# First pair loaded once and doubled in SBUF by DVE; POOL's order in the first pair changed, in an attention + MoE + MLP kernel

## The chip, the cores and the metric

The kernel runs on one core of one Trainium2 chip. The metric is the device time of one execution in microseconds (us). Six engines appear in the rows: PE (matrix engine; PEld is its weight loads), DVE, ACT and POOL (vector, scalar and general engines), and SP, which here only issues DMAs. ACTq and SPq are the DMA issues of ACT and SP.

## The reference

```python
# attention: q, k, v are (4, 8, 576, 64) f32, tau = 0.02
scores = (q @ k.T) / 8
thresh = max(scores, -1) - tau
attn = softmax(where(scores >= thresh, scores, -1e9))
x = (attn @ v) as (2304, 512)
# top-1 mixture of 8 experts, 512 -> 1024 -> 512, relu, weighted by the gate
# MLP 512 -> 2048 -> 512 with g = h - tanh(h)
```

The change lies in the attention, nearly all of it in what happens before the first of 16 pairs of heads can be scored, and during that pair.

## The kernel before, in words

The program is written by hand as one instruction stream per engine, with semaphores between them. The order on each engine is the order of the calls in its block. There is no scheduler.

**Attention.** The 32 heads are 16 pairs (`PAIRS`), p = 0 to 15; a is the head in the pair. A pair has 576 rows: four blocks of 128 (`JT`) and a tail of 64 (`HALF`). It is worked off in nine units (`UNITS`), n = 9p to 9p + 8, each one 128-row block of one head against all 576 keys; the ninth is both tails. Per unit: PE computes `scores(n)` (L906), DVE takes the negated row maximum (`row_max`, L1226), ACT the exponential (`exponent`, L1579), POOL the threshold from the maximum (`threshold`, L698), DVE masks the exponentials with it (`mask`, L1234), PE transposes the result (`turn`, `turn_tail`, L920, L928), ACT copies it out of PSUM, PE multiplies by v (`weigh`, L942). The score banks are three deep: `scores(n)` waits for `mask(n - 3)`.

**High and low parts.** q and k are used in float32 as a rounded high part and a rest: two matmuls in place of one. The layout that PE reads (`q_dup`, `k_hl`) has d on 64 partitions twice over, once for the high and once for the low part.

**Pairs 1 to 15** are prepared while the pair before is worked off: `load_qk(p)` on SP, `turn_raw` and `turn_ends` on PE (L883, L859), `copy_raw` and `copy_ends` on ACT, then `split_q(p, a)` and `split_k(p, a)` on POOL (two instructions each: L677 and L679, L689 and L691), then one DMA each on SP to the other 64 partitions (`spread_q`, `spread_k`, L516, L521). `scores(9p)` waits for the DMAs of head 0, `scores(9p + 1)` for those of head 1.

**Pair 0** has a way of its own, without those DMAs. Its rows are loaded twice side by side by the loads themselves: `twice` reads each row of 64 values with a broadcast dimension of 2, so that `first_in` holds (row, row) and one transpose gives both copies of d on 128 partitions. SP issues, for a = 0 and then a = 1, q of head a (L546) and the tails of q and k (L548); ACT issues tau and then k of both heads (L1617, L1619). PE transposes in the order q0, k0, tails 0, q1, k1, tails 1 (`turn_first`, L865, `turn_first_ends`, L871), each waiting for its own DMA; four transposes of `ident` follow (`keep_warm`, L876), then `scores(0)` and `scores(1)`. ACT writes the high parts (`high_first(a)`, L1547 to L1554), DVE the low parts (`split_first(a)`, L1296 to L1307, four instructions). `scores(a)` of pair 0 waits for all four of `split_first(a)`.

**POOL in a pair** makes the nine thresholds, the four splits for the next pair, the divisors of this pair (`divisors`, L703), and in pairs 1 to 8 two pieces of the split of the experts' weights. What stands in this order:

```python
threshold(n + 2)
split_q(p + 1, 0); split_q(p + 1, 1)
threshold(n + 3); threshold(n + 4)
threshold(n + 5); split_k(p + 1, 0); threshold(n + 6); split_k(p + 1, 1)
threshold(n + 7); threshold(n + 8); divisors(p, 0, JT)
```

DVE takes its work in the order of L1313 to L1354: among it `row_max(n + 4)`, `mask(n + 3)`, `mask(n + 4)`, `row_max(n + 5)`, `row_max(n + 6)`, `mask(n + 5)`, and after `mask(n + 6)` the reciprocals of POOL's divisors (L1240), before `mask(n + 7)`. After the attention follow routing, experts and MLP, which wait for the attention's end by semaphores and hold no fixed times.

Of the kernel before, what the change touches and what calls it, by code (L numbers as in the profile page):

```python
# [14 lines left out]
P = 128  # L15


def attention_moe_mlp(nc, q, k, v, tau, w_gate, w1, w2, w_in, w_out, out):
    B, H, S, D = q.shape
# [5 lines left out]
    JT = S // P  # L25
    HALF = S - JT * P
# [52 lines left out]
    q_pairs = q.rearrange("b (g two) s d -> (b g) two s d", two=2)  # L79
    k_pairs = k.rearrange("b (g two) s d -> (b g) two s d", two=2)  # L80
    v_pairs = v.rearrange("b (g two) s d -> (b g) two s d", two=2)

    with ExitStack() as ctx:
# [3 lines left out]
        def sem(name):  # L87
            return ctx.enter_context(nc.semaphore(name))
# [155 lines left out]
        k_landed = [sem(f"k_landed{i}") for i in range(2)]  # L244
        first_head = [[sem(f"first_{x}{a}") for a in range(2)] for x in "qk"]
        first_tails = [sem(f"first_tails{a}") for a in range(2)]
        first_trans = [sem(f"first_trans{a}") for a in range(2)]
        first_high = [sem(f"first_high{a}") for a in range(2)]
        first_low = [sem(f"first_low{a}") for a in range(2)]
# [14 lines left out]
        thr_ready = sem("thr_ready")  # L264
# [82 lines left out]
        def full_rows(pairs, p):  # L347

            return pairs[bass.ds(p, 1), :, 0:JT * P, :].rearrange("o h (p j) d -> p (o h) (j d)", j=JT)

        def tail_rows(pairs, p):
            return pairs[bass.ds(p, 1), :, JT * P:S, :].rearrange("o h p d -> p (o h) d")
# [31 lines left out]

            return 2 * P - HALF if p // HP % 2 else 2 * P

        def twice(pairs, a):

            return full_rows(pairs, 0)[:, a, :].rearrange("p (j d) -> p j d", j=JT).unsqueeze(2).to_broadcast([P, JT, 2, D])

        def first_bank(x, a):
            return ps[:, (4, 5, 6, 7)[2 * a + x], :]
# [97 lines left out]
        def _(sp):  # L490
# [52 lines left out]

            kept = x_tokens.rearrange("(t p) d -> p t d", p=P)
            for a in range(2):
                sp.dma_start(first_in[:, 2 * a, :, :, :], twice(q_pairs, a)).then_inc(first_head[0][a], 16)  # L546
                for x, src in enumerate((q_pairs, k_pairs)):
                    sp.dma_start(first_ends[x * HALF:(x + 1) * HALF, a, :, :],  # L548
                                 tail_rows(src, 0)[:, a, :].unsqueeze(1).to_broadcast([HALF, 2, D])
                                 ).then_inc(first_tails[a], 16)  # L550
            load_qk(1)
            load_v(0)
# [73 lines left out]
        def _(pool):  # L626
# [68 lines left out]
            def threshold(n):  # L695
                b = n % 4
                pool.wait_ge(nmax_ready, n + 1)
                pool.tensor_scalar(thresh[:, b:b + 1], neg_max[:, b:b + 1], -1.0, minus_tau[:, 0:1], ALU.mult, ALU.add  # L698
                                   ).then_inc(thr_ready, 1)
# [57 lines left out]
            for p in range(PAIRS + 1):  # L757
                n = UNITS * p
                now, more = p < PAIRS, p + 1 < PAIRS
                if p >= 1:  # L760
                    divisors(p - 1, JT, 2 * JT)
                    divisors(p - 1, 2 * JT, UNITS)
                if now:
                    threshold(n)
                if p >= 1:
                    divide_tail(p - 1)
                if not now:
                    continue
                threshold(n + 1)
                threshold(n + 2)  # L770
                if more:
                    pool.wait_ge(thr_ready, n + 3)
                    split_q(p + 1, 0)
                    split_q(p + 1, 1)
                threshold(n + 3)
                threshold(n + 4)
                if p >= 1 and piece < EARLY_PIECES:
                    split_piece(piece)
                    piece += 1
                threshold(n + 5)  # L780
                if more:
                    pool.wait_ge(thr_ready, n + 6)
                    split_k(p + 1, 0)
                threshold(n + 6)
                if more:
                    pool.wait_ge(thr_ready, n + 7)
                    split_k(p + 1, 1)
                threshold(n + 7)
                threshold(n + 8)
                divisors(p, 0, JT)  # L790
                if p >= 1 and piece < EARLY_PIECES:
                    split_piece(piece)
                    piece += 1
# [60 lines left out]
        def _(pe):  # L854
# [5 lines left out]
                             ).then_inc(raw_trans, 1)  # L860

            def turn_first(x, a):
                pe.wait_ge(first_head[x][a], 16)
                for j in range(JT):
                    mm = pe.transpose(first_bank(x, a)[:, j * P:(j + 1) * P],  # L865
                                      first_in[:, 2 * a + x, j, :, :].rearrange("p w d -> p (w d)"), ident[:, :])
                mm.then_inc(first_trans[a], 1)

            def turn_first_ends(a):
                pe.wait_ge(first_tails[a], 32)  # L870
                pe.transpose(ps[:, 2 + a, 0:P], first_ends[:, a, :, :].rearrange("p w d -> p (w d)"), ident[:, :]  # L871
                             ).then_inc(first_trans[a], 1)

# [344 lines left out]
        def _(dve):  # L1218
# [88 lines left out]
                dve.tensor_tensor(k_ends, first_end(1, a)[o, :].unsqueeze(1).to_broadcast([HALF, 2, HALF]),  # L1307
                                  k_ends.bitcast(F32), ALU.subtract).then_inc(first_low[a], 1)

            for a in range(2):  # L1310
                split_first(a)
            dve.wait_ge(act_loaded, 1)
            for p in range(PAIRS + 1):  # L1313
                n = UNITS * p
# [229 lines left out]
        def _(act):  # L1544
# [71 lines left out]

            act.dma_start(tau_in[:, :], tau.rearrange("(o a) -> o a", o=1).to_broadcast([P, 1])).then_inc(s_tau, 16)  # L1617
            for a in range(2):
                act.dma_start(first_in[:, 2 * a + 1, :, :, :], twice(k_pairs, a)).then_inc(first_head[1][a], 16)  # L1619
            act.wait_ge(s_ident, 1)  # L1620
            act.activation(rec[:, 0:1], ident[:, 0:1], ACT.Exp).then_inc(act_loaded, 1)
            act.wait_ge(act_loaded, 1)
# [198 lines left out]
```

## Time and profile before

| | |
|---|---|
| median of 3 runs | 1090.57 us (1089.77 to 1091.09) |
| profiled execution: its time, its span | 1086.2 us, 1084.1 us |
| PE busy, share of the span | 1042.3 us, 96% |
| POOL | 785.4 us, 72% |
| DVE | 673.7 us, 62% |
| ACT | 469.0 us, 43% |
| DMA queues q1 (SP), q10 (ACT), share of 16 engines | 27.3%, 3.8% |

The profile comes from one execution, 4.4 us below the median of the timed ones; its times are compared with its own span. Spans count from the first instruction. A chain of waits is followed back from the last instruction to what released each step; a row of it is a stretch of time that decided the end. In a timeline the time in brackets is the idle time of that engine ahead of the instruction and what ended it. PE is nearly always busy, so what the start of the kernel costs shows only in a view that is cut to the start.

### The profile page before, as it was taken

The page shows a single profiled execution, that of the slowest core. Times are in us where ns is not written, and L with a number is a line of the kernel's source. Part 1 is how long each engine was busy: PE and PEld are TensorE (multiplying, and loading weights), DVE is VectorE, ACT ScalarE, POOL GpSimd, SP SyncE. Part 2 cuts the span into 40 slices and gives each one's busy share as a digit, 9 for nine tenths or more (in the row PEclk, how much of TensorE's full clock was granted, in tenths as well). Part 3 has the DMA queues.
Part 4 walks back from the last instruction along what each step waited for, and adds up shares of the span by engine and source line. Part 5 has one row for each costly group of instructions (what it writes and reads, how often), then busy time and mean ns, then how long its engine had stood idle before and what let it go on. Part 6 is the DMA issues. An engine that isn't in the chain of part 4 may idle for free.

```text
span 1084.1 us, 18472 instructions
## 1 busy us (share of the span) xinstructions
PE 1042.3 (96%) x5928; PEld 869.4 (80%) x5929; DVE 673.7 (62%) x1396; ACT 469.0 (43%) x945; POOL 785.4 (72%) x794
## 2 busy tenths in 40 slices
PE   6999999999995989999999999999999999999997
PEld 5767767777774778888888888999999999999995
DVE  5777777777786132322234226997777777777775
ACT  5777777777763122222222224433343333333332
POOL 4788888666632867967899803888878778787885
PEclk9999999999998999999999999999999999999999
DMA  6464575554532555635564521010000100000000
GB/s 120 112 173 127 149 207 119 159 133 110 152 113 68 201 193 178 209 126 194 179 214 171 210 79 58 1 31 10 20 30 27 33 10 21 30 20 11 11 20 29
DMA packets 100487, 110.01 MB, mean 101 GB/s; under 512 B 64896, under 2 KB 64896, under 8 KB 99904
## 3 DMA queue, kind: packets, MB, share of 16 engines
q1 hardware_dynamic: 88160, 85.73, 27.3%
q10 hardware_dynamic: 9136, 13.15, 3.8%
q0 software_dynamic: 3120, 10.24, 2.5%
q8 instruction: 38, 0.62, 0.3%
q14 instruction: 33, 0.27, 0.1%
HBM read 68.01 MB, written 27.32 MB: 88 GB/s over the span
## 4 chain that ended last, share of the span: by engine, by line
PE 78%; POOL 11%; issue 5%; DVE 3%; ACT 2%; DMA 1%; POOLq 0%; SPq 0%; ACTq 0%; DVEq 0%
PE ps L1150 19%; PE ps L1165 18%; PE ps L1131 12%; PE ps L1109 11%; PE ps L942 4%; PE ps L906 4%; PE ps L920 4%; POOL k_low L691 2%; PE ps L1119 2%; POOL q_dup L679 2%; POOL x_sorted L796 2%; POOL thresh L698 1%; POOL k_hl L689 1%; PE ps L928 1%; PE ps L969 1%
## 5 line engine op out<-in xcount | busy, mean ns | idle before, releaser
L835 POOL TENSOR_SCALAR x_sb<-h_sq 128x384 f32<-128x384 f32 x96 | 148.6, 1548 | 8.1
L1131 PE MATMUL ps<-ring,hT 128*128 x600 | 144.6, 397 | 3.6 <-POOL ring L652 3.4
L1109 PE MATMUL ps<-ring,xT 128*128 x600 | 142.6, 393 | 1.0 <-DVE xT L1441 0.8
L644 POOL TENSOR_TENSOR ring<-x_sb,ring 128x2048 fp32r<-128x2048 f32 x30 | 138.1, 4604 | 2.5
L1234 DVE SCALAR_TENSOR_TENSOR probs<-ps,thresh,probs 128x576 f32<-128x576 f32 x144 | 115.4, 811 | 38.5 <-ACT probs L1579 25.0
L1131 PEld LDWEIGHTS ps<-ring,hT 128*128 128x128 f32 x600 | 111.9, 190 | 26.8 <-issue 4.2
L832 POOL TENSOR_SCALAR poly<-h_sq 128x384 f32<-128x384 f32 x96 | 58.8, 613 | 99.5 <-ACT h_sq L1729 92.0
L1109 PEld LDWEIGHTS ps<-ring,xT 128*128 128x128 f32 x600 | 110.8, 188 | 23.2 <-issue 1.4
L906 PE MATMUL ps<-k_hl,q_dup 128*128 128x288 f32 (+1 forms) x640 | 117.3, 314 | 1.2 <-DVE probs L1234 1.1
L1226 DVE TENSOR_REDUCE neg_max<-ps 128x1 f32<-128x576 f32 x144 | 106.6, 749 | 13.4 <-PE ps L906 13.1
L834 POOL TENSOR_TENSOR poly<-poly,h_sq 128x384 f32<-128x384 f32 x96 | 104.6, 1089 | 8.0
L1150 PE MATMUL ps<-x2T_odd,ring 128*128 128x384 f32 x576 | 108.8, 337 | 0.0
L1165 PE MATMUL ps<-ring,gT_odd 128*128 128x512 f32 x432 | 108.1, 394 | 0.6 <-DVE gT_odd L1441 0.6
L1165 PE MATMUL ps<-ring,gT_even 128*128 128x512 f32 x432 | 108.6, 395 | 0.0
L1150 PE MATMUL ps<-x2T_even,ring 128*128 128x384 f32 x576 | 108.6, 337 | 0.0
L1579 ACT ACTIVATE probs<-ps,neg_max 128x576 f32<-128x576 f32 x144 | 104.8, 740 | 6.0 <-DVE neg_max L1226 5.0
L1150 PEld LDWEIGHTS ps<-x2T_odd,ring 128*128 128x128 f32 x576 | 102.4, 188 | 4.2
L1150 PEld LDWEIGHTS ps<-x2T_even,ring 128*128 128x128 f32 x576 | 102.3, 188 | 3.9
L1729 ACT ACTIVATE h_sq<-ps 128x384 f32<-128x384 f32 x96 | 47.0, 490 | 118.7 <-PE ps L1150 114.1
L1702 ACT ACTIVATE hT<-ps 128x512 fp32r<-128x512 f32 x50 | 27.2, 598 | 164.3 <-DVE y_sb L1465 157.6
L1492 DVE SCALAR_TENSOR_TENSOR poly<-poly,h_sq 128x384 f32<-128x384 f32 x96 | 55.0, 573 | 68.0 <-POOL poly L834 68.0
L920 PE MATMUL ps<-ident,probs 128*128 128x128 f32 x576 | 89.7, 278 | 5.3 <-ACT pT_b L1605 2.6
(186 smaller groups left out, 1806.8 us busy)
## 6 DMA issues: line engine op xcount, KB each, us to landing
x_sb<-in_moe_w_dram SPq DMA_DIRECT2D x26, 1024.0 KB, 6.1
q_dup<-q_dup SPq DMA_DIRECT2D x30, 288.0 KB, 3.9
y_ranked<-y_sb ACTq DMA_DIRECT2D x25, 256.5 KB, 3.6
x_sorted<-y_sb SPq DMA_DIRECT2D x12, 514.0 KB, 5.3
xs<-x_sorted ACTq DMA_DIRECT2D x22, 257.0 KB, 2.8
k_hl<-k_low SPq DMA_DIRECT2D x30, 160.0 KB, 2.4
v_in<-in_v_dram SPq DMA_DIRECT2D x32, 128.0 KB, 2.6
raw_early<-in_moe_w_dram SPq DMA_DIRECT2D x16, 256.0 KB, 3.7
```

Source lines behind the costliest of these rows:

```text
L644: pool.tensor_tensor(ring[:, low:low + CHUNK], raw, ring[:, high:high + CHUNK].bitcast(F32), ALU.subtract).then_inc(w_ready, 1)
L834: pool.tensor_tensor(poly[:, b, :], poly[:, b, :], h_sq[:, b, :], ALU.mult).then_inc(poly_ready, 1)
L835: pool.tensor_scalar(is_large[:, b, :], h_sq[:, b, :], T_SQ, None, ALU.is_ge).then_inc(large_ready, 1)
L906: mm = pe.matmul(scores_of(n)[0:rows, c, :], q_dup[s][:, a, f, cols], k_hl[s][:, a, k0 + c * CH:k0 + (c + 1) * CH], start=(f == 0), stop=( ...
L920: mm = pe.transpose(turn_place(n)[:, j * P:(j + 1) * P], probs_of(n)[:, k0 + j * P:k0 + (j + 1) * P], ident[:, :])
L1109: mm = pe.matmul(psS[:, 0, n, :], xT[:, px, c * P:(c + 1) * P], ring[:, bass.ds(lo + (pw * SLOT + c * F + n * 512), 512)], start=(c == 0 a ...
L1131: mm = pe.matmul(psO[:, 0, :], hT[:, px, c * P:(c + 1) * P], ring[:, bass.ds(lo + (pw * SLOT + DC * F + c * DM), DM)], start=(c == 0 and p ...
L1150: mm = pe.matmul(hid(b), ring[:, at:at + P], x2T[g % 2][:, px, c, :], start=(c == 0 and px + pw == 0), stop=(c == DC - 1 and pw == 1))
L1165: mm = pe.matmul(out_bank(j), gT[b % 2][:, px, j * P:(j + 1) * P], ring[:, at:at + DM], start=(b == 0 and px + pw == 0), stop=(b == NB - 1 ...
L1226: dve.tensor_reduce(neg_max[:, n % 4:n % 4 + 1], scores_of(n), AX.XY, ALU.max, negate=True).then_inc(nmax_ready, 1)
L1234: dve.scalar_tensor_tensor(out=by_halves(probs_of(n)), in0=scores_of(n), scalar=thresh[:, b:b + 1], in1=by_halves(probs_of(n)), op0=ALU.is ...
L1579: act.activation(by_halves(probs_of(n)), scores_of(n), ACT.Exp, bias=neg_max[:, n % 4:n % 4 + 1]).then_inc(exp_ready, 1)
```

## The change

Two things. First: the loads of pair 0 bring each row once, into the first of the two places (`[..., 0, :]`), and DVE copies it to the second (`twice_rows`, `twice_ends`), six copies in SBUF; PE's transposes wait for DVE (`first_twice`) and not for the DMA. DVE issues them in the order q0, k0, tails 0, q1, k1, then `split_first(0)`, tails 1, `split_first(1)`. Second: on POOL, in pair 0 only, thresholds 3 and 4 stand ahead of the second q split, and threshold 6 ahead of the first k split. All later pairs keep their order.

```diff
-        def twice(pairs, a):
-            return full_rows(pairs, 0)[:, a, :].rearrange("p (j d) -> p j d", j=JT).unsqueeze(2).to_broadcast([P, JT, 2, D])
+        def first_rows_of(pairs, a):
+            return full_rows(pairs, 0)[:, a, :].rearrange("p (j d) -> p j d", j=JT)
...
-                sp.dma_start(first_in[:, 2 * a, :, :, :], twice(q_pairs, a)).then_inc(first_head[0][a], 16)
+                sp.dma_start(first_in[:, 2 * a, :, 0, :], first_rows_of(q_pairs, a)).then_inc(first_head[0][a], 16)
                 for x, src in enumerate((q_pairs, k_pairs)):
-                    sp.dma_start(first_ends[x * HALF:(x + 1) * HALF, a, :, :],
-                                 tail_rows(src, 0)[:, a, :].unsqueeze(1).to_broadcast([HALF, 2, D])
+                    sp.dma_start(first_ends[x * HALF:(x + 1) * HALF, a, 0, :], tail_rows(src, 0)[:, a, :]
                                  ).then_inc(first_tails[a], 16)
...
                     split_q(p + 1, 0)
+                if p == 0:
+                    threshold(n + 3)
+                    threshold(n + 4)
+                    pool.wait_ge(thr_ready, n + 5)
+                if more:
                     split_q(p + 1, 1)
-                threshold(n + 3)
-                threshold(n + 4)
+                if p > 0:
+                    threshold(n + 3)
+                    threshold(n + 4)
...
                 threshold(n + 5)
+                if p == 0:
+                    threshold(n + 6)
                 if more:
                     pool.wait_ge(thr_ready, n + 6)
                     split_k(p + 1, 0)
-                threshold(n + 6)
+                if p > 0:
+                    threshold(n + 6)
...
             def turn_first(x, a):
-                pe.wait_ge(first_head[x][a], 16)
+                pe.wait_ge(first_twice[a], x + 1)
...
             def turn_first_ends(a):
-                pe.wait_ge(first_tails[a], 32)
+                pe.wait_ge(first_twice[a], 3)
...
-            for a in range(2):
-                split_first(a)
+            def twice_rows(x, a):
+                dve.wait_ge(first_head[x][a], 16)
+                dve.tensor_copy(first_in[:, 2 * a + x, :, 1, :], first_in[:, 2 * a + x, :, 0, :]).then_inc(first_twice[a], 1)
+
+            def twice_ends(a):
+                dve.wait_ge(first_tails[a], 32)
+                dve.tensor_copy(first_ends[:, a, 1, :], first_ends[:, a, 0, :]).then_inc(first_twice[a], 1)
+
+            twice_rows(0, 0)
+            twice_rows(1, 0)
+            twice_ends(0)
+            twice_rows(0, 1)
+            twice_rows(1, 1)
+            split_first(0)
+            twice_ends(1)
+            split_first(1)
...
-                act.dma_start(first_in[:, 2 * a + 1, :, :, :], twice(k_pairs, a)).then_inc(first_head[1][a], 16)
+                act.dma_start(first_in[:, 2 * a + 1, :, 0, :], first_rows_of(k_pairs, a)).then_inc(first_head[1][a], 16)
```

DVE at the start of the program, as changed; `first_q0` and the like are the loads' semaphores, `first_high0` is ACT's high part of head 0:

```order
L1321 COPY pT_a<-pT_a 128x4x64 [waits first_q0,s_tau_ready]
L1321 COPY pT_a<-pT_a 128x4x64 [waits first_k0]
L1325 COPY pT_a<-pT_a 128x64 [waits first_tails0]
L1321 COPY pT_a<-pT_a 128x4x64 [waits first_q1]
L1321 COPY pT_a<-pT_a 128x4x64 [waits first_k1]
L1305 SCALAR_TENSOR_TENSOR q_dup<-ps,q_scale,q_dup 128x512 [waits first_high0]
L1310 TENSOR_TENSOR k_hl<-ps,k_hl 64x512 [waits first_high0]
L1312 SCALAR_TENSOR_TENSOR q_dup<-ps,q_scale,q_dup 128x64 [waits first_high0]
L1316 TENSOR_TENSOR k_hl<-ps,k_hl 64x2x64
L1325 COPY pT_a<-pT_a 128x64 [waits first_tails1]
L1305 SCALAR_TENSOR_TENSOR q_dup<-ps,q_scale,q_dup 128x512 [waits first_high1]
```

Before, the first of the eight `split_first` instructions stood directly behind tau; now five copies stand ahead of it, and one between the two groups of four.

POOL in pair 0 from threshold 2 on, before (L698 is a threshold, L677 and L679 a q split, L689 and L691 a k split):

```order
L677 TENSOR_SCALAR q_dup<-q_raw 64x576 [waits raw_copied,thr_ready]
L679 TENSOR_TENSOR q_dup<-q_raw,q_dup 64x576 [waits q_high]
L677 TENSOR_SCALAR q_dup<-q_raw 64x576 [waits raw_copied,q_split]
L679 TENSOR_TENSOR q_dup<-q_raw,q_dup 64x576 [waits q_high]
L698 TENSOR_SCALAR thresh<-neg_max,minus_tau 128x1 [waits nmax_ready,q_split]
L698 TENSOR_SCALAR thresh<-neg_max,minus_tau 128x1 [waits nmax_ready] x2
L689 TENSOR_SCALAR k_hl<-k_raw 64x640 [waits raw_copied,thr_ready]
L691 TENSOR_TENSOR k_low<-k_raw,k_hl 64x640 [waits k_high]
L698 TENSOR_SCALAR thresh<-neg_max,minus_tau 128x1 [waits nmax_ready,k_split]
L689 TENSOR_SCALAR k_hl<-k_raw 64x640 [waits raw_copied,thr_ready]
```

The same place as changed:

```order
L677 TENSOR_SCALAR q_dup<-q_raw 64x576 [waits raw_copied,thr_ready]
L679 TENSOR_TENSOR q_dup<-q_raw,q_dup 64x576 [waits q_high]
L698 TENSOR_SCALAR thresh<-neg_max,minus_tau 128x1 [waits nmax_ready,q_split]
L698 TENSOR_SCALAR thresh<-neg_max,minus_tau 128x1 [waits nmax_ready]
L677 TENSOR_SCALAR q_dup<-q_raw 64x576 [waits raw_copied,thr_ready]
L679 TENSOR_TENSOR q_dup<-q_raw,q_dup 64x576 [waits q_high]
L698 TENSOR_SCALAR thresh<-neg_max,minus_tau 128x1 [waits nmax_ready,q_split]
L698 TENSOR_SCALAR thresh<-neg_max,minus_tau 128x1 [waits nmax_ready]
L689 TENSOR_SCALAR k_hl<-k_raw 64x640 [waits raw_copied,thr_ready]
L691 TENSOR_TENSOR k_low<-k_raw,k_hl 64x640 [waits k_high]
L689 TENSOR_SCALAR k_hl<-k_raw 64x640 [waits raw_copied,thr_ready,k_split]
```

Thresholds 3 and 4 now stand between the two q splits, and both k splits follow each other with no threshold between them.

## Rows read from the trace of the kernel before

**Rows 1.** Chain of waits, first 62 us: start us, us, what

```profile
2.94 6.22 DMA pT_a<-in_q_dram
...
9.20 1.97 PE ps L865 x8
11.38 0.85 PE ps L876 x4
12.24 2.07 PE ps L906 x8
...
25.75 1.32 PE ps L906 x8
```

**Rows 2.** Timeline of the start: start us, us, engine, line, what [idle before]

```profile
3.85 0.15 DVE L1221 TENSOR_SCALAR q_scale<-tau_in 128x1 f32<-128x1 f32 x1 [3.85 <-DMA tau_in<-in_tau_dram]
...
5.05 2.34 PE L865 MATMUL ps<-ident,pT_a 128*128 128x128 f32 x8 [2.26 <-DMA pT_a<-in_q_dram]
...
6.29 0.69 ACT L1547 ACTIVATE q_dup<-ps,q_scale 128x512 fp32r<-128x512 f32 x1 [2.13 <-PE ps L865]
...
7.10 0.75 DVE L1296 SCALAR_TENSOR_TENSOR q_dup<-ps,q_scale,q_dup 128x512 fp32r<-128x512 f32 x1 [3.03 <-ACT q_dup L1547]
...
11.08 0.75 DVE L1296 SCALAR_TENSOR_TENSOR q_dup<-ps,q_scale,q_dup 128x512 fp32r<-128x512 f32 x1 [1.31 <-ACT q_dup L1547]
...
12.64 0.27 DVE L1307 TENSOR_TENSOR k_hl<-ps,k_hl 64x128 fp32r<-64x128 f32 x1
```

**Rows 3.** Lines L546, then L507, first 21 us: issue to landing

```profile
DMA to landing us min/median/max: 4.3/5.2/6.2
...
DMA to landing us min/median/max: 2.5/2.5/2.5
```

**Rows 4.** Stretch 5 to 9 us: us, busy of each engine, PEclk, DMA share, GB/s

```profile
5.00:9.00 4.00, 2.71 (x9) 1.61 (x9) 1.45 (x2) 1.64 (x4) 1.55 (x10) 1.00 1.35 209
```

**Rows 5.** Timeline, pair 1: DVE's scaling of 256 columns and a copy

```profile
45.78 0.43 DVE L1262 TENSOR_TENSOR x_sb<-ps,rec 128x256 f32<-128x256 f32 x1
...
46.12 0.27 DVE L1268 COPY x_sb<-ps 64x128 f32<-64x128 f32 x1
```

**Rows 6.** Timeline: POOL setting constants at 4 us

```profile
4.00 0.29 POOL L724 TENSOR_SCALAR_AFFINE_SELECT before<-before 128x128 f32<-128x128 f32 x1 [0.23 <-POOL oT_b L721]
```

**Rows 7.** Two stretches of PEld: us, busy (x), PEclk, DMA share, GB/s

```profile
10.00:10.70 0.70, 0.70 (x4) 1.00 1.05 203
14.40:15.20 0.80, 0.71 (x6) 1.00 0.18 10
```

**Rows 8.** Timeline of pair 0 from its fourth unit on

```profile
19.19 0.67 POOL L677 TENSOR_SCALAR q_dup<-q_raw 64x576 fp32r<-64x576 f32 x1
19.20 0.74 ACT L1579 ACTIVATE probs<-ps,neg_max 128x576 f32<-128x576 f32 x1
...
20.61 0.74 ACT L1579 ACTIVATE probs<-ps,neg_max 128x576 f32<-128x576 f32 x1
...
21.83 0.82 DVE L1234 SCALAR_TENSOR_TENSOR probs<-ps,thresh,probs 128x576 f32<-128x576 f32 x1 [2.38 <-POOL thresh L698]
...
23.31 1.42 DVE L1226 TENSOR_REDUCE neg_max<-ps 128x1 f32<-128x576 f32 x2
...
24.52 0.72 POOL L689 TENSOR_SCALAR k_hl<-k_raw 64x640 fp32r<-64x640 f32 x1
...
27.32 0.73 POOL L689 TENSOR_SCALAR k_hl<-k_raw 64x640 fp32r<-64x640 f32 x1
...
29.78 0.50 POOL L698 TENSOR_SCALAR thresh<-neg_max,minus_tau 128x1 f32<-128x1 f32 x2
...
30.60 0.18 DVE L1240 RECIPROCAL rec<-den 128x4 f32<-128x4 f32 x1 [2.00 <-POOL den L703]
...
33.39 0.42 PEld L883 LDWEIGHTS ps<-ident,q_in 128*128 128x128 f32 x4 [0.26 <-DVE lg_parts L1272]
```

**Rows 9.** Line L521, the k spread of pair 1: issue to landing

```profile
DMA to landing us min/median/max: 2.3/2.4/2.4
```

More of the change, by code:

```diff
@@ L246, in attention_moe_mlp @@
         first_tails = [sem(f"first_tails{a}") for a in range(2)]
+        first_twice = [sem(f"first_twice{a}") for a in range(2)]
         first_trans = [sem(f"first_trans{a}") for a in range(2)]
```

## The prediction

> **What bounds the kernel now.** The change touches the first 33 us of 1084, so I did not start from the shares of busy time but from the chain of waits, cut to the start. There [rows 1] the end of the program hangs on one transfer, then on PE: q of head 1 is issued at 2.94 us and lands at 9.16; PE turns q1 and k1 (eight transposes, 1.97 us) and the tails of head 1, is done at 11.38, runs four warm-up transposes and eight score matmuls, and `scores(1)` ends at 14.31. The reader is to see that before 9.2 us no engine is the limit, the load is. The second place is in pair 0: DVE stands idle for 2.38 us before `mask(3)`, waiting for a threshold that POOL makes only after two q splits, and for 2.00 us before its reciprocals, behind POOL's second k split [rows 8]. Third, nearly everything behind pair 0 is PE work that follows itself, and experts and MLP start from the attention's end. I take it that a microsecond won before pair 1 is won at the end.
>
> **The loads.** Each of four head loads loses 128 KB of 256, each of four tail loads 16 of 32: 576 KB less. While they ran, 209 GB/s came in [rows 4], so they are worth 2.8 us of queue; what stands ahead of or beside q1 (all but the tails of head 1) is worth 2.7. q1 then lands at 9.16 - 2.7 = 6.5 at the latest. At the earliest it takes the 2.5 us of a 128 KB load at a quiet time [rows 3], 2.94 + 2.5 = 5.4. For q0 the ends are 5.03 - 0.6 = 4.4 (its own 128 KB less) and 4.1, since DVE is held by tau and its two small operations until then [rows 2]; I take 4.25, the middle.
>
> The Trainium skill (DMA: Bandwidth & Descriptors, Anatomy of one DMA) puts a transfer at about 2.0 us fixed plus its bytes over 436 GB/s. By that the 576 KB are worth only 1.35 us, and most of a load's time would stay. Here 209 GB/s were measured on these very packets, so the trace does not agree on the rate; what the page's rate would do is the first rival.
>
> **The copies.** No row before shows a copy from SBUF to SBUF on DVE. The nearest are a copy of 128 columns, 0.27 us, and a multiplication of 256 columns, 0.43 us [rows 5]; both read PSUM. For 256 columns I take 0.35, between them, for a tail copy 0.2. Of six copies four run before DVE has anything else to do (its first subtraction was at 7.10, [rows 2]) or while PE turns the matrices before. On the path lie the first and the last. If POOL's setting of constants, such as the 0.29 us at 4.00 [rows 6], and DVE's copy kept each other out, the first copy would come up to 0.3 later.
>
> That they do is what the Trainium skill says (SBUF — State Buffer, SBUF: two separate sides): a two-port DVE operation and a GpSimd one lock each other out for a whole instruction. By it my sum would be -2.9 instead of -3.2; no row here shows it.
>
> **The path after the copies.** PE starts at 4.25 + 0.35 + 0.05 = 4.65 instead of 5.05. Fed without a wait, it needs twice 1.97 and twice the 0.21 between 11.17 and 11.38 [rows 1], 4.36 us, so it is through at 9.0. It asks for q1 at 4.65 + 1.97 + 0.21 = 6.85; q1 is there and doubled by 5.75 to 6.85. So PE's wait for loads is gone. What is late next is DVE: it can start `split_first(0)` 2.05 us after PE's start (5.05 to 7.10 in [rows 2]), at 6.7, and not before k1 is doubled: at 5.4 + 0.7 = 6.1 or 6.5 + 0.7 = 7.2. I take 6.8. Its four instructions took 1.83 us (11.08 to 12.91, [rows 2]): 8.65. Then the tails of head 1 are doubled, 8.85, PE turns them at 8.9 and is done at 9.15 instead of 11.38 (-2.2), and `split_first(1)` ends at 10.7 instead of 12.91 (-2.2). ACT's high parts are not late: its part for q1 can start when PE has turned q1, about 7.8.
>
> From 9.15 come the warm-up transposes, 0.85, and the scores, 2.07: 12.1 instead of 14.31, **-2.2**. But those eight matmuls took 1.32 us at 25.75 [rows 1]. A weight load took 0.175 us around 10.3 and 0.12 around 14.8 [rows 7], with a granted clock of 1.00, the level of 2.4 GHz, printed for both. So PE ran slower than later until just before 14 us, after having worked without a long pause from 9.20 on. Now it works so from 4.65 on. If it is quick by then, `scores(0)` is through at about 10.3, `scores(1)` starts at 10.75 behind DVE and takes half of 1.32: 11.4, **-2.9**. I take **-2.5** for the first part, between the two. The late end (k1 doubled at 7.2) costs 0.4 and gives -1.8.
>
> **POOL's order** (times of before; the shift above is added). Threshold 3 comes at 19.2, where the second q split began, and `mask(3)` waits only for ACT's exponential, which ends at 19.94: 20.0 instead of 21.83. `mask(4)` waits for the next one, 21.35, and ends at 22.2; the two maxima that began at 23.31 begin at 22.2 and 23.0, the second held by the scores [rows 8]. The second q split is 0.65 later, from 19.85 to 22.0; its DMA is needed only at 30, so it costs nothing, as long as POOL is back for threshold 5 at 23.0, and it is. Threshold 6 now precedes the k splits: the maximum is there at 23.75, the threshold at 24.1, the first k split starts at 24.2 instead of 24.52 (-0.3). Between the starts of the two lay 2.80 us (24.52 to 27.32) with threshold 6 in them; a k split by itself takes 2.46 (27.32 to 29.78), so the second starts another 0.35 sooner. Thresholds 7 and 8 come at 29.1 instead of 29.78, and DVE's reciprocals behind them 0.7 earlier. PE itself wins 0.9 at `scores(8)`, but the spread of k for head 1, issued at 29.0 and 2.4 us on its way [rows 9], holds `scores(10)` until 31.4, and PE waits for DVE before it turns q of pair 2, at 33.39 [rows 8]. So **-0.7** passes, with ends -0.9 (PE's own) and +0.3 (second rival).
>
> **Sum.** -2.5 - 0.7 = -3.2 us against the profiled 1086.2, so 1083.0 there; that execution lay 4.4 below the median, and I apply the difference to the median: 1090.57 - 3.2 = **1087.4**. Its own range is 1086.4 to 1088.4. A measurement can tell some 0.2%, 2.2 us, from no change, so the limit for faster is 1088.4.
>
> **Rivals.**
> 1. *The loads gain only half.* A quiet load of 128 KB takes 2.5 us [rows 3] where 209 GB/s would need 0.6, so much of a load's time does not go with its bytes. If only half of the 2.7 us is won, q1 lands at 7.8, k1 is doubled at 8.5, the two groups of subtractions and the copy between them (1.83 + 0.2 + 1.83) end at 12.4, -0.5; with POOL -1.2: 1089.4. Against: the queues were full in that stretch, and there the rate counts [rows 4]. The page's rate, above, gives the same 1.35 us.
> 2. *POOL's order costs.* If `mask(3)` and `mask(4)` come no sooner, threshold 6 waits for a maximum that ends at 24.7, the first k split starts at 25.2, +0.7, of which the threshold that no longer stands between them gives back 0.35: +0.3. With -2.5: 1088.4. Against: DVE's 2.38 us of idle time has no other cause in [rows 8].
> 3. *Slower: DVE's queue blocks itself.* `split_first(0)` stands behind the copies of q1 and k1. If q1 came at 9.16 as before, they end at 9.9, and the subtractions at 9.9 + 3.86 = 13.75 instead of 12.91, +0.85; with POOL's +0.3, 1091.7. It decides from q1 at 8.3 on (12.91 - 3.86 - 0.7). Against: half the bytes cannot take the same time at 209 GB/s.
> 4. *It does nothing.* The gain is taken up by a later wait, 1090.6. Against: the end of pair 0 is on the chain, and what follows depends on it alone.
>
> **How the numbers follow.** Forecast 0.64, rival 1 0.13, rival 2 0.12, rival 3 0.06, rival 4 0.05. Faster by over 0.2%: the forecast and half of rival 2, 0.70. Slower: half of rival 3 and 0.01 for the unnamed, 0.04. Within: 0.26. The range goes from both best ends, -2.9 - 0.9 = -3.8, less 0.5 for the scatter of the median, 1086.2, to rival 1 with some scatter, 1089.8; rivals 3 and 4 and the forecast's tails, under 2 in 10, stay outside.
>
> **What would show it.** Right: PE's first transpose of pair 0 at 4.5 to 4.8 us, no wait over 0.3 us in it before the tails of head 1, `scores(1)` done at 11.4 to 12.1; six copies of 0.2 to 0.43 us; the idle time before `mask(3)` under 0.5 us; threshold 7 14.8 us behind the end of `scores(1)` (15.5 before). Wrong: q1's landing after 7 us, a DVE copy over 0.5 us, or a new wait of PE for `k_hl` at the start of pair 1.

## The result and the profile after

| | before | after |
|---|---|---|
| median | 1089.99 us (20 runs, 1088.41 to 1093.2) | 1087.37 us (20 runs, 1084.95 to 1091.28) |
| ratio, 95% interval | | 0.9977 (0.9968 to 0.9987) |
| profiled execution: time, span | 1086.2, 1084.1 us | 1086.81, 1084.9 us |

The change saves 2.6 us (1.4 to 3.5), 0.23%. The forecast was 1087.4. The two spans don't show it, the one of after is even longer; why is told further down. So I compare three marks: **M0**, where PE first turns q for pair 1; **M1**, the same for pair 2; **M2**, DVE's first routing operation, which ends the attention.

| mark (us) | before | after | moved |
|---|---|---|---|
| M0 | 14.09 | 11.46 | -2.63 |
| M1 | 33.40 | 29.79 | -3.61 |
| M2 | 335.17 | 331.61 | -3.56 |

What is won by M1 arrives at M2: none of the pairs between takes any of it back. The shares of the page hardly move; PE is at 96% as before, and queue q1 is at 26.6% where it was at 27.3% (busy time and instructions of each engine, then packets, MB and share of the two queues):

```profile
PE 1042.9 (96%) x5928; PEld 870.4 (80%) x5929; DVE 676.1 (62%) x1402; ACT 469.6 (43%) x945; POOL 784.6 (72%) x794
...
q1 hardware_dynamic: 86880, 85.40, 26.6%
q10 hardware_dynamic: 8112, 12.88, 3.6%
```

The start of after, in its chain of waits (start us, us, what), against [rows 1]:

```profile
0.73 3.37 DMA pT_a<-in_q_dram
4.20 0.47 DVE pT_a L1321
4.71 1.13 PE ps L874 x4
5.95 0.70 ACT q_dup L1570
6.67 0.75 DVE q_dup L1305
7.45 0.69 DVE k_hl L1310
8.18 0.28 DVE q_dup L1312
8.49 0.29 DVE k_hl L1316
8.82 0.20 DVE pT_a L1325
9.04 0.75 DVE q_dup L1305
```

The transfer of 6.22 us is gone. One of 3.37 us is left, and from 5.95 on the chain no longer runs over loads or PE but over ACT and DVE, whose queue holds the low parts of both heads and the copy of the tails between them. The same stretch in the timeline (in brackets the idle time before and its releaser), against [rows 2] and [rows 7]:

```profile
4.20 0.87 DVE L1321 COPY pT_a<-pT_a 128x256 f32<-128x256 f32 x2 [0.43 <-DMA pT_a<-in_q_dram]
4.71 1.57 PEld L874 LDWEIGHTS ps<-ident,pT_a 128*128 128x128 f32 x8 [2.33 <-DVE pT_a L1321]
...
5.86 0.52 DVE L1321 COPY pT_a<-pT_a 128x256 f32<-128x256 f32 x2
...
6.67 0.75 DVE L1305 SCALAR_TENSOR_TENSOR q_dup<-ps,q_scale,q_dup 128x512 fp32r<-128x512 f32 x1 [0.28 <-ACT q_dup L1570]
...
9.07 0.33 PE L880 MATMUL ps<-ident,pT_a 128*128 128x128 f32 x1 [0.47 <-DVE pT_a L1325]
9.12 0.47 PEld L885 LDWEIGHTS ps<-ident 128*128 128x128 f32 x4
...
10.83 0.80 PE L915 MATMUL ps<-k_hl,q_dup 128*128 128x288 f32 x4 [0.47 <-DVE k_hl L1316]
11.33 0.49 PEld L892 LDWEIGHTS ps<-ident,q_in 128*128 128x128 f32 x4
```

Head 1 is copied at 5.86, where before it had not landed until 9.16. PE asks for the tails of head 1 and waits 0.47 us for DVE. Pair 0 from its fourth unit on, against [rows 8]:

```profile
17.30 0.82 DVE L1243 SCALAR_TENSOR_TENSOR probs<-ps,thresh,probs 128x576 f32<-128x576 f32 x1 [0.52 <-ACT probs L1602]
...
21.04 0.27 POOL L698 TENSOR_SCALAR thresh<-neg_max,minus_tau 128x1 f32<-128x1 f32 x1 [0.38 <-DVE neg_max L1235]
21.26 0.72 POOL L689 TENSOR_SCALAR k_hl<-k_raw 64x640 fp32r<-64x640 f32 x1
...
23.71 0.72 POOL L689 TENSOR_SCALAR k_hl<-k_raw 64x640 fp32r<-64x640 f32 x1
...
26.16 0.51 POOL L698 TENSOR_SCALAR thresh<-neg_max,minus_tau 128x1 f32<-128x1 f32 x2
...
26.99 0.18 DVE L1249 RECIPROCAL rec<-den 128x4 f32<-128x4 f32 x1 [2.25 <-POOL den L703]
```

`mask(3)` now waits 0.52 us for ACT instead of 2.38 for POOL. DVE still waits for the divisors behind POOL's second k split, 2.25 us instead of 2.00; that wait has moved with the rest and is no shorter.

### The profile page after: what moved, and what is told of

It reads as the page before. It is cut to its first block, busy times and chain, and to the rows that moved or that the text cites. A ratio compares the mean times of both kernels' runs of the same rounds, so it can differ in the third digit from the quotient of the medians.

```text
span 1084.9 us, 18478 instructions
## 1 busy us (share of the span) xinstructions
PE 1042.9 (96%) x5928; PEld 870.4 (80%) x5929; DVE 676.1 (62%) x1402; ACT 469.6 (43%) x945; POOL 784.6 (72%) x794
## 3 DMA queue, kind: packets, MB, share of 16 engines
q1 hardware_dynamic: 86880, 85.40, 26.6%
## 4 chain that ended last, share of the span: by engine, by line
PE 82%; POOL 7%; issue 5%; DVE 3%; ACT 2%; DMA 1%; POOLq 0%; ACTq 0%; DVEq 0%
PE ps L1159 19%; PE ps L1174 18%; PE ps L1140 13%; PE ps L1118 13%; PE ps L951 5%; PE ps L929 4%; PE ps L915 4%; PE ps L1128 2%; POOL k_low L691 2%; POOL q_dup L679 1%; PE ps L937 1%; PE ps L978 1%; POOL thresh L698 1%; PE ps L1102 1%; POOL k_hl L689 1%
## 5 line engine op out<-in xcount | busy, mean ns | idle before, releaser
L1725 ACT ACTIVATE hT<-ps 128x512 fp32r<-128x512 f32 x50 | 27.3, 597 | 158.3 <-DVE y_sb L1488 142.1
```

## Experiments

All edits are against the changed kernel unless said otherwise. Theory: two independent gains, fewer bytes before M0 and POOL's order between M0 and M1. Rival: the gain comes from one of them, or from the DVE waits that come with the copies.

**1. The loads alone.** POOL's part is as before.

```diff
-                if p == 0:
-                    threshold(n + 3)
-                    threshold(n + 4)
-                    pool.wait_ge(thr_ready, n + 5)
-                if more:
                     split_q(p + 1, 1)
...
-                if p == 0:
-                    threshold(n + 6)
```

> The loads and the copies as changed, POOL's order as before. Marks: M0, PE's first turn of q for pair 1 (14.09 us before, 11.46 changed); M1, its first turn of q for pair 2 (33.40 and 29.79); M2, the first routing operation on DVE, ps L1367 in the kernel before (335.17 and 331.61). Theory (the two parts add up and each is kept to the end of the attention): M0 11.46, M1 33.40 - 2.65 = 30.75, M2 332.5, time 2.6 us below before in the mean, less or more by what happens during the scatter. Rival (without the new order POOL eats up part of what the loads give, since the q splits wait for nothing new): M1 31.5 or later.

1087.98 us, ratio 0.9986 (0.9972 to 1.0001). M0 11.46, as after; M1 30.70. So with the new loads POOL's order is worth the 0.91 us between 30.70 and 29.79.

**2. POOL's order alone.** Loads and copies are as before.

```diff
-                sp.dma_start(first_in[:, 2 * a, :, 0, :], first_rows_of(q_pairs, a)).then_inc(first_head[0][a], 16)
+                sp.dma_start(first_in[:, 2 * a, :, :, :], twice(q_pairs, a)).then_inc(first_head[0][a], 16)
...
-            twice_rows(0, 0)
...
+            for a in range(2):
+                split_first(a)
```

> The loads as before, POOL's order as changed. Theory: M0 14.09 as before, M1 33.40 - 0.96 = 32.44, the idle time before mask(3) 0.5 us instead of 2.38, M2 334.2, time 1 us below before. Rival (the order pays only because the scores of pair 0 start earlier while the loads of pair 1 stay): M1 within 0.2 of 33.40.

1089.23 us, ratio 0.999 (0.9975 to 1.0006). M1 31.75, so the loads are worth 1.96 us there. DVE waits 0.52 us ahead of `mask(3)`, for ACT, as in the changed kernel. M0 came at 13.43, 0.66 before its place in the profile of before, though nothing ahead of it had changed. The next run was made for that.

**3. The kernel before, once more.**

> The kernel before once more, profiled, for two things in which executions may differ. Theory: PE's pace turns quick somewhere between the tails of head 1 and the first turn for pair 1, so M0 lies between 13.4 and 14.1 and M1 0 to 0.66 below 33.40; and the stall of PE during the scatter (L1131 for the first item over 10 us) is there as in the four other profiled executions, with a span of 1087 to 1089. Rival (the stall comes from the change): no stall, 1084.1 again.

1090.04 us in one run, M0 13.41, M1 33.03, M2 334.83. Its weight loads (timeline of PEld):

```profile
10.78 0.87 PEld L876 LDWEIGHTS ps<-ident 128*128 128x128 f32 x4
11.63 1.70 PEld L906 LDWEIGHTS ps<-k_hl,q_dup 128*128 128x128 f32 x8
13.28 0.49 PEld L883 LDWEIGHTS ps<-ident,q_in 128*128 128x128 f32 x4
```

In the profile of before the eight took 2.12 us and the next four 0.60. Of the 0.68 us at M0, 0.19 come from q1, which PE turns from 9.01 on instead of 9.20; the other 0.49 come with PE, which becomes quick sooner. At M1 0.37 of the 0.68 are left. Against this run the change moves M0 by -1.95, M1 by -3.24 and M2 by -3.22 us, and POOL's order alone (run 2), with nearly the same M0, moves M1 by -1.28: with the old loads the order is worth more than the 0.91 of run 1.

**4. The changed kernel again,** in the same batch as 1, 2 and 5.

> The changed kernel once more, for the part behind the attention. Theory (what was lost between 355 and 380 us of its profiled execution is an event that some executions have and others have not): M0, M1, M2 again at 11.46, 29.79, 331.6 within 0.1, the end anywhere from 3.6 below to 1 above the 1084.1 of before, median 2.5 to 3.5 below before. Rival (coming 3.6 us earlier makes the stretch slower every time): the same stall again, PE's first down projection (L1140) taking over 10 us instead of 5.7, and a span of 1084 to 1086.

1086.97 us, ratio 0.9975 (0.996 to 0.9989), M0 11.47, M1 29.79. In this batch, against 1089.73 of before, the loads alone gave -1.75, POOL's order alone -0.50, both -2.76 us. Each interval is some 3 us wide, and those of the two halves include no change, so the marks have to carry the split.

**5. Copies without fewer bytes:** the loads write each row twice as before, DVE copies all the same.

```diff
-            return full_rows(pairs, 0)[:, a, :].rearrange("p (j d) -> p j d", j=JT)
+            return full_rows(pairs, 0)[:, a, :].rearrange("p (j d) -> p j d", j=JT).unsqueeze(2).to_broadcast([P, JT, 2, D])
```

> As changed, but the loads bring every row twice as before, and DVE still copies and PE still waits for DVE. Theory (the bytes are the gain, the copies cost little): q1 lands at 9.2 as before, DVE's copies of q1 and k1 end at 9.7, and the eight subtractions and the tails' copy behind them end at about 13.6: M0 14.6 to 14.9, later than before by 0.5 to 0.8; M1 about 34.0. Rival (the gain comes from the order of DVE and PE, not from the bytes): M0 under 13.

1091.17 us, ratio 1.0005 (0.9987 to 1.0023), M0 14.52, M1 33.32. DVE's timeline:

```profile
9.12 0.50 DVE L1322 COPY pT_a<-pT_a 128x256 f32<-128x256 f32 x2 [1.00 <-DMA pT_a<-in_q_dram]
9.53 0.74 DVE L1306 SCALAR_TENSOR_TENSOR q_dup<-ps,q_scale,q_dup 128x512 fp32r<-128x512 f32 x1
```

This is the third rival built on purpose. M0 was expected at 14.6 to 14.9 and M1 at about 34.0, so the loss is smaller than expected. The low parts of head 0 stand behind the copy of q1 and start at 9.53 instead of 7.10; M0 is 1.1 later than in run 3, and POOL's order gives most of that back by M1 (33.32 against 33.03). So the smaller loads are the gain, the copies a price. With the bytes the number of packets falls, by 2304 of 256 bytes each; which of the two counts no run here tells apart.

**6. PE in place of DVE:** no copies; PE turns each row block twice, 64 columns wide, into the two halves of the bank.

```diff
-                    mm = pe.transpose(first_bank(x, a)[:, j * P:(j + 1) * P],
-                                      first_in[:, 2 * a + x, j, :, :].rearrange("p w d -> p (w d)"), ident[:, :])
+                    for w in range(2):
+                        mm = pe.matmul(first_bank(x, a)[w * D:(w + 1) * D, j * P:(j + 1) * P],
+                                       first_in[:, 2 * a + x, j, 0, :], ident[:, :], start=True, stop=True)
```

> As changed, but no copies: the loads bring each row once, and PE multiplies it by the identity twice, into the lower and the upper 64 partitions of PSUM: 36 matmuls of 64 output partitions in place of 18 of 128. Theory (DVE is the limit from 6.67 us on; the copies and the wait for them cost some 0.5): q0 can start at 4.2 instead of 4.71, no copy stands between the two groups of subtractions. If two matmuls of 64 cost as much as one of 128, M0 10.9; if twice as much, PE is through at 4.2 + 8 = 12.2 and M0 is 14. I expect the middle, 11.5 to 12.5, no gain on the changed kernel.

M0 12.46, M1 30.81: a microsecond behind the changed kernel (1086.93 us, 0.9972, 0.996 to 0.9984, does not resolve that). The timeline of PEld says why:

```profile
4.17 3.28 PEld L875 LDWEIGHTS ps<-ident,pT_a 128*64 128x64 f32 x32 [1.79 <-DMA pT_a<-in_q_dram]
```

PE starts 0.54 earlier, since it waits for no copy. But the 16 matmuls of head 0 appear as 32 loads, two for each, where a transpose appears as one. They take 3.28 us; the changed kernel's eight take 1.57.

**7. The tails of head 1 doubled by POOL,** which is idle from 6.9 us on.

```diff
+            pool.wait_ge(first_tails[1], 32)
+            pool.tensor_scalar(first_ends[:, 1, 1, :], first_ends[:, 1, 0, :], 1.0, 0.0, ALU.mult, ALU.add
+                               ).then_inc(first_tails[1], 1)
...
-            twice_ends(1)
```

> As changed, but POOL, which has nothing to do from 6.9 to 11.5 us, doubles the tails of head 1 in place of DVE. Theory (DVE's queue sets the end of the first scores): the second group of subtractions starts 0.2 earlier, M0 11.26, M1 29.6, and PE's wait of 0.87 before those tails is gone; time 0.2 below the changed kernel, not measurable. Rival (PE's wait for the tails sets it): M0 11.0 or less.

M0 11.24, M1 29.56: PE's wait of 0.47 us is gone, and DVE's queue is 0.22 shorter. 1087.25 us, ratio 0.9983 (0.9969 to 0.9997).

**8. Fourteen warm-up transposes instead of four** (`WARM_LOADS`), so that PE works from 1.66 to 4.71.

> As changed, but 14 warm-up transposes instead of 4 ahead of the loads, so that PE works from 1.7 to about 4.7 us, when it used to wait. Theory (PE's pace depends on what it did before): the turns of pair 0 run at 0.12 to 0.14 us per weight load instead of 0.2, eight in 1.1 us instead of 1.57; DVE, held by its copies until 6.4, starts its subtractions 0.2 to 0.3 earlier, M0 11.2. Rival (the pace turns at a fixed time or by itself): weight loads as before, 1.57 us for eight, M0 11.46.

A miss: M0 stayed at 11.46 (1086.46 us, 0.9965, 0.9949 to 0.998). PE's timeline:

```profile
4.71 1.85 PE L874 MATMUL ps<-ident,pT_a 128*128 128x128 f32 x8
...
6.50 1.04 PE L874 MATMUL ps<-ident,pT_a 128*128 128x128 f32 x8
9.07 0.33 PE L880 MATMUL ps<-ident,pT_a 128*128 128x128 f32 x1 [1.53 <-DVE pT_a L1325]
```

The first eight weight loads took 1.57 us as before, where 1.1 had been expected. The second eight turns took 1.04 us instead of 1.91 (1.41 to 1.92 in the other executions with these loads and copies and four warm-up transposes). PE then waited 1.53 us for DVE instead of 0.47. DVE's queue is the limit here, as the chain of after says.

**9. Threshold 6 back between the k splits.**

```diff
-                if p == 0:
-                    threshold(n + 6)
...
-                if p > 0:
-                    threshold(n + 6)
+                threshold(n + 6)
```

> As changed, but threshold 6 stands between the two k splits again; thresholds 3 and 4 stay ahead of the second q split. From M0 to M1 the kernel before takes 19.3 to 19.6 us, the changed one 18.33. Theory (the early masks give PE its 0.9, and the k splits, which follow on threshold 5 already, start earlier but with a threshold between them): M1 - M0 between 18.2 and 18.5, so threshold 6's place decides nothing. Rival (as my sum had it: thresholds 7 and 8 and DVE's reciprocals set the end of the pair, and threshold 6's place gives 0.35 of it): M1 - M0 18.7.

M1 29.93, from M0 18.46 us against 18.33. Its place is worth 0.13 us (one execution of each); the other 0.78 of the 0.91 are left for thresholds 3 and 4.

**10. The new order in all pairs** (`if p == 0` becomes true everywhere, `if p > 0` false).

> As changed, but POOL's new order in all pairs. Theory (in pairs 1 to 15 PE is busy for 19.5 of 19.8 us, so there is no wait to remove): each pair is shorter by 0.05 us at most, M2 - M1 stays within 0.5 of 301.8, time that of the changed kernel. Rival (DVE waits for late thresholds in each pair as in pair 0, 8.5 us of such waits in twelve pairs): 0.2 to 0.5 us a pair, M2 3 to 7 us earlier and a time below 1084.

The largest miss: 1096.94 us, ratio 1.0061 (1.0043 to 1.0079), M2 342.16. Pair 1 alone loses 0.74 us (its end 50.31 against 49.57). POOL's timeline there:

```profile
36.60 0.26 POOL L698 TENSOR_SCALAR thresh<-neg_max,minus_tau 128x1 f32<-128x1 f32 x1 [1.68 <-DVE neg_max L1235]
36.95 0.67 POOL L677 TENSOR_SCALAR q_dup<-q_raw 64x576 fp32r<-64x576 f32 x1
...
41.78 0.72 POOL L689 TENSOR_SCALAR k_hl<-k_raw 64x640 fp32r<-64x640 f32 x1
...
46.69 0.51 POOL L698 TENSOR_SCALAR thresh<-neg_max,minus_tau 128x1 f32<-128x1 f32 x2
```

And in the changed kernel:

```profile
34.65 0.67 POOL L677 TENSOR_SCALAR q_dup<-q_raw 64x576 fp32r<-64x576 f32 x1
...
40.66 0.72 POOL L689 TENSOR_SCALAR k_hl<-k_raw 64x640 fp32r<-64x640 f32 x1
...
45.92 0.50 POOL L698 TENSOR_SCALAR thresh<-neg_max,minus_tau 128x1 f32<-128x1 f32 x2
```

In pair 1 POOL waits 1.68 us for a maximum, before a threshold that could come later, with the second q split and a piece of the experts' weights still to do. The first k split starts 1.12 us later; with no threshold between the k splits 0.35 of it comes back, and thresholds 7 and 8 come 0.77 later.

It is tempting to put all of this down to the pieces, which pair 0 doesn't have. The marks say otherwise. From one first turn of q to the next, pairs 1 to 8 lose 0.65 to 0.75 us each (pair 6, in which PE also stands still for 1.70 us with no wait that the profile shows, 2.38), and pairs 9 to 13, which have no piece, still lose 0.49 to 0.53. In pair 9 of the changed kernel POOL is busy for 12.97 of 19.76 us and idle for 2.81 ahead of threshold 5. With the new order it waits for three maxima there (1.67, 1.20 and 0.75 us); the last of these waits, for threshold 6, now stands ahead of both k splits, and the first of them starts 11.77 us behind the turn of q instead of 10.76. The maxima themselves come no sooner: in pair 1 DVE begins those of thresholds 5 and 6 at 39.39 and 40.48 against 39.38 and 40.47. In pair 0 they do come sooner, because there the early masks end a wait of 2.38 us; in pair 1 of the changed kernel the longest wait of a mask for a threshold is 0.80. So the order pays where a late threshold holds the masks back, and costs elsewhere.

**11. POOL quiet during the first copies.** The changed kernel's first two copies took 0.87 us, the next two 0.52. The edit makes POOL wait before the constant at 4.00:

```diff
+            pool.wait_ge(first_twice[0], 2)
             pool.affine_select(before[:, :], before[:, :], [[1, P]], ALU.is_gt, -1.0, base=0,
```

> The changed kernel, but POOL makes its constants (from the one that stood at 4.00 us on) only when q and k of head 0 are doubled, so POOL is idle while DVE makes its first two copies. In the changed kernel these two took 0.87 us together from 4.20 on, beside eight POOL instructions; the next two took 0.52. If DVE's copy and POOL's instructions hold each other up: the first two copies take 0.5 us together, the first starts at 4.15 to 4.2, PE's first transpose of head 0 moves from 4.71 to about 4.55, and the first turn of q for pair 1 from 11.46 to 11.3 to 11.4; the last constant of POOL ends at about 7.7 instead of 6.9, before its first threshold at 11.5, and costs nothing. If the 0.87 us has another cause (the second copy waits for k inside the group, whose load lands at 4.7): the group still spans 0.75 to 0.9 us and PE still starts at 4.7. Time the same as the changed kernel in both cases, 0.997 to 0.998 of the kernel before.

M0 11.22, M1 29.56; 1087.78 us, ratio 0.9975 (0.9965 to 0.9985). DVE's timeline:

```profile
4.13 0.29 DVE L1322 COPY pT_a<-pT_a 128x256 f32<-128x256 f32 x1 [0.43 <-DMA pT_a<-in_q_dram]
4.63 0.29 DVE L1322 COPY pT_a<-pT_a 128x256 f32<-128x256 f32 x1 [0.20 <-DMA pT_a<-in_k_dram]
5.35 0.29 DVE L1326 COPY pT_a<-pT_a 128x64 f32<-128x64 f32 x1 [0.42 <-DMA pT_a<-in_k_dram]
5.79 0.71 DVE L1322 COPY pT_a<-pT_a 128x256 f32<-128x256 f32 x2 [0.16 <-DMA pT_a<-in_q_dram]
```

The first copy takes 0.29 us instead of 0.47 (chain of after), and PE starts at 4.48 instead of 4.71; 0.07 of that is q0, copied from 4.13 on instead of 4.20. The constants, now a microsecond later, stand beside the tails' copy and the copies of head 1: these take 0.29 instead of 0.19 and 0.71 instead of 0.52. The delay goes where POOL's constants go. POOL pays as well: its iota at 4.47 took 0.23 us beside the copies of after and 0.14 in before, where DVE did nothing then. So the two engines hold each other up, by 0.1 to 0.2 us at each of these places. The rival, that the 0.87 us is only k0's landing, falls for that part; k0's copy did start 0.20 us late for its load.

**12. Experiments 7 and 11 together:** POOL waits for all four copies, doubles the tails of head 1, then makes its constants.

> The two gains put together: POOL is idle until all four head copies of DVE are through, then doubles the tails of head 1 itself, then makes its constants. With POOL idle a copy of 256 columns takes 0.25 to 0.29 us, as in the run before, and PE starts at 4.48; the copies of head 1 end at about 6.3 instead of 6.5 there, the tails of head 1 are doubled at 6.5 to 6.8, so PE runs to its first scores without a wait for copies. First turn of q for pair 1: 11.46 - 0.24 (as with the quiet POOL) - 0.22 (as with POOL's tails) = 11.0; for pair 2 about 29.35 instead of 29.79. If DVE's subtractions beside the constants, which now lie between 6.7 and 9.0, are held up in the same way, 0.1 to 0.3 of it is lost: 11.1 to 11.3. Time 1086.9 against 1087.4 of the changed kernel, which these runs cannot tell apart.

M0 11.11, M1 29.45, M2 330.93, the earliest of all versions. M0 and M1 are 0.1 later than expected, as q0 is copied from 4.23 on, not 4.13. The copies took 0.29, 0.29, 0.20 and, for two, 0.49 us. DVE's subtractions beside the constants took 0.75 and 0.69, as after: those aren't held up. 1086.76 us, ratio 0.9957 (0.9943 to 0.9972); the kernel before had a median of 1091.97 in that batch, 2 us above the others, so the ratio flatters it. Beside 1087.37 and 1086.97 of the changed kernel the 0.3 us by which M0 and M1 come sooner are too small to measure.

## Why the prediction was right

| step | predicted | measured |
|---|---|---|
| first copy starts, PE starts | 4.25, 4.65 | 4.20, 4.71 |
| q1 lands | 5.4 to 6.5 | by 5.86 |
| `split_first(0)` starts | 6.8 | 6.67 |
| tails of head 1 turned | 8.9 | 9.07 |
| `split_first(1)` ends | 10.7 | 10.77 |
| `scores(1)` ends | 11.4 to 12.1 | 11.63 |
| first part, at M0 | -2.5 (-2.2 to -2.9; -1.8 with k1 late) | -2.63; -1.95 against run 3 |
| POOL's order | -0.7 (-0.9 to +0.3) | -0.91 (run 1 and after); -1.28 (runs 3 and 2) |
| sum, at M2 | -3.2 | -3.56; -3.22 against run 3 |
| time | -3.2 | -2.6 (-3.5 to -1.4) |

The mechanism was right: the load of q1 was the wait, DVE's queue is what comes after it, POOL's order shortens the wait for the threshold, and all of it arrives at M2. That the number was hit to 0.03 us is luck. 1087.4 was a gain of 3.2 us taken from 1090.57, the median of three runs; with twenty runs the kernel before stands at 1089.99, 0.6 lower, and the gain came out at 2.6, 0.6 smaller, so the two errors cancel. Two more errors cancel inside the sum. Against run 3 the first part is -1.95, outside its range, and POOL's order with what else comes by M1 is -1.29, outside its own (the -0.91 of run 1 only touches the end of it); together they give -3.24 where -3.2 was forecast. Of three executions with the old loads and no copies, two have M0 at 13.4, and the one that the forecast was worked out from has it at 14.09.

**Loads.** q1 was issued at 2.77, took 3.1 us instead of 6.2 and was copied from 5.86 on. That is 3.3 us sooner than before (0.17 of it because it was issued sooner), more than the 2.7 that the rate of [rows 4] gave, and inside the two ends of 5.4 and 6.5. The first rival, half the gain, would have put q1 at 7.8; it falls. By the 2.0 us and 436 GB/s of the Trainium skill (DMA: Bandwidth & Descriptors, Anatomy of one DMA) it would be 7.8 as well (fitted there to DMAs that GpSimd issues; these are issued by SP and ACT), and the trace does not agree: in these full queues the bytes went at 209 GB/s, less than half that rate, and taking them away gave more.

**Copies.** The place was right: of the six copies the chain of after holds the first (4.20) and the last (8.82), as forecast. The others end by 6.38, and DVE then still waits 0.28 us for ACT. The size was right for the last (0.20) and not for the first: 0.47 us, where the sum had 0.35 and the signs allowed 0.43. With POOL quiet it takes 0.29, less than forecast. From 6.67 to 10.77 DVE's queue is the path, and runs 7 and 8 show it: a copy less there gains 0.22 us, a quicker PE nothing. What I listed as "late next is DVE" was right and stays the limit.

The lock of the Trainium skill (SBUF — State Buffer, SBUF: two separate sides), worth 0.3 us by my working, is there: run 11 shows 0.2 us on the first copy. The trace agrees with it in kind, with no number from the page. It was inside the error of the other terms.

**PE's pace** was the largest doubt (0.7 us of difference between the ends). In after PE became quick between the start of the second group of turns and the tails at 9.07. My middle value hit against the profile of before, but not as a middle between a slow and a quick PE: the scores ran quick and waited for DVE, and `scores(1)` ended at 11.63, inside the 11.4 to 12.1. The row of before that I took for the slow end was one of two that this kernel gives: in run 3 PE was quick before 13.28 us.

**POOL's order** was undersized, 0.7 against 0.91, and the parts were mis-sized in both directions: threshold 6's place gave 0.13 (run 9), not the 0.35 I had from the distance between the k splits; thresholds 3 and 4 gave 0.78. `mask(3)` waits 0.52 us, not under 0.5, and 1.9 us of its old wait are gone, as forecast. Thresholds 7 and 8 came 14.5 us behind the end of `scores(1)`, not 14.8. Rival 2 (+0.3) falls. Run 10 shows that its mechanism, threshold 6 waiting for a maximum that isn't there yet and holding up the k splits, is real in the later pairs, with a piece to split or without.

**Rivals 3 and 4.** Run 5 is rival 3: it needs q1 after 8.3, and q1 came at 5.9. Rival 4 falls with M2.

**The profiled execution** was a poor base for a comparison of spans. It lay 4.4 us below the median. I applied the difference to the median; taken from the profiled execution alone, the forecast would have been 1083.0. From M2 on the shown execution of before took 748.9 us, the thirteen others of this study 751.9 to 758.0, run 3 of the same kernel 753.3. PE in the expert phase of before:

```profile
366.24 5.74 PE L1131 MATMUL ps<-ring,hT 128*128 x24
```

and in run 3, the same kernel:

```profile
367.28 1.63 PE L1131 MATMUL ps<-ring,hT 128*128 x6
370.59 0.40 PE L1131 MATMUL ps<-ring,hT 128*128 x1 [1.67 <-issue]
371.29 0.59 PE L1131 MATMUL ps<-ring,hT 128*128 x1 [0.30 <-issue]
373.40 0.59 PE L1131 MATMUL ps<-ring,hT 128*128 x1 [1.53 <-issue]
374.78 0.58 PE L1131 MATMUL ps<-ring,hT 128*128 x1 [0.80 <-issue]
376.19 5.76 PE L1131 MATMUL ps<-ring,hT 128*128 x14 [0.82 <-issue]
```

Twenty-four matmuls that took 5.7 us in one execution take 14.7 in the other, while POOL issues its indirect DMAs. A part of that is PE's clock: after the halts the granted clock fell to 0.61 between 370 and 375 us and to 0.50, the level of 1.2 GHz, between 375 and 380, where it is 1.00 in before. After shows the same (364.99 to 378.7). Not all of it arrives at the end: before then waits 3.45 us for POOL at 382.98, a wait that run 3 and after don't have. The kernel before does it too, so it is no effect of the change. It lasts longer than all the change brings, and hides the gain in the spans: from M2 on after took 753.3 us, 4.4 more than before.

## To carry over

A wait for a load in the first microseconds is worth its length only down to the next limit: q1 came 3.3 us sooner, 2.0 to 2.6 of it reached M0, and DVE's queue was the limit from there. Test it with a mark at a fixed instruction behind it, not with the spans of two executions, and profile the kernel before twice: M0 moved by 0.68 us between two executions of one kernel. When a load's work goes to an engine, look at the order of that engine's queue first: four of the six copies cost nothing, the first and the one between the subtractions were paid for in full, and with late loads (run 5) the same order costs more than it brings. An order of thresholds and splits that helps the pair in which a late threshold held the masks back costs 0.5 to 0.75 us in each of the others; try it per stage.

## What the runs showed of the hardware

- PE's weight loads of 128x128 took 0.20 us each from 4.71 on (1.57 for eight) and 0.12 from 9.12 on (0.47 for four), with the same granted clock printed, the level of 2.4 GHz:

```profile
4.00:7.00 3.00, 2.29 (x12) 1.00 0.62 136
9.00:12.00 3.00, 2.24 (x19) 1.00 0.56 126
```

(PEld of after: us, busy and count, PEclk, DMA share, GB/s). The kernel before became quick before 13.28 us in one execution and at 13.9 in the other, worth 0.49 us at M0. With fourteen transposes ahead of the turns the second eight turns took 1.04 us, with four 1.41 to 1.92 in eight executions. What decides the moment is open.

- A weight load of 64 columns took 0.10 us (3.28 for 32) at the slow pace, half of one of 128 (0.20). A float32 matmul against the identity appeared as two loads, a transpose as one, so turning a block by two matmuls of 64 cost PE 0.41 us against 0.20 for one transpose of the doubled block.
- DVE copies between places in SBUF and POOL's run of memsets, iotas and selects held each other up by 0.1 to 0.2 us (first copy 0.47 us beside them, 0.29 without; POOL's iota at 4.47 0.23 against 0.14); DVE subtractions that read PSUM were not slowed beside the same POOL instructions (0.75 and 0.69 us with and without). Which of POOL's instructions does it was not tried.
- In 13 of 14 profiled executions PE stood still between 340 and 395 us, while POOL issued indirect DMAs, for 3.3 to 8.7 us in all and up to 5.8 in a row, with no wait that the profile shows ("issue"); in the fourteenth, the profile of before, for 0.16. ACT and DVE have such stretches there too. What they wait for no run here tried.
